# Splitting a weight piece one slot later, with the early weight loads, products and magnitudes moved between slots

### Which function is being tuned?

```python
# q, k, v: (4, 8, 576, 64) f32
scores = scale * np.matmul(q, k.transpose(0, 1, 3, 2))
kth = np.partition(scores, -32, axis=-1)[..., -32:-31]
scores = np.where(scores >= kth, scores, -1e9)
attn = np.exp(scores - scores.max(-1, keepdims=True))
attn = attn / (attn.sum(-1, keepdims=True) + 1e-09)
x = np.matmul(attn, v)          # to (2304 tokens, 512)
h = x @ w_in                    # 512 x 2048
g = h * (1.0 / (1.0 + np.exp(-1.702 * h)))
x = g @ w_out                   # 2048 x 512
a, b = x @ w1, x @ w2           # 512 x 1024 each
y = ((a * b) @ w3) @ w_out2     # 1024 x 1024, 1024 x 512
```

### What was edited?

- The high part of a piece is made on ScalarE one slot after its load is asked for, behind the score copy of that slot, and no longer at the end of the slot of the load. The low part stays in the slot where it was.
- The products of w3 and the second w_out begin in slot 3 and not in slot 4, with one and not two of them in slots 8, 12, 17 (weighing slots) and 20.
- w_in is loaded in four slots and not in two. The magnitudes of w2 are summed before three of the four of w_in, and the last magnitudes come in slot 19 and not in slot 17; the scales follow (those of w1 and w2 in slot 19, that of w_in in slot 23).
- At the start the second w_out and half of w3 are loaded before v and not behind it. The sums, the bound and the first split of the first v come one slot later.
- The load of the first piece waits for five of the magnitudes, and the first high part for all eight column sums.

```diff
--- before.py
+++ after.py
@@ -92,27 +92,28 @@
 
 X2_SPREAD = CT + 1
 
-PRODUCTS_IN_SLOT = {4: 2, 5: 2, 6: 2, 7: 2, 8: 2, 9: 1, 10: 2, 11: 2, 12: 2, 13: 1, 14: 2, 15: 2, 16: 2, 17: 2, 18: 2,
-                    19: 2, 20: 2}
+PRODUCTS_IN_SLOT = {3: 2, 4: 2, 5: 2, 6: 2, 7: 2, 8: 1, 9: 2, 10: 2, 11: 2, 12: 1, 13: 2, 14: 2, 15: 2, 16: 2, 17: 1,
+                    18: 2, 19: 2, 20: 1}
 PRODUCT_SLOTS = [slot for slot, n in PRODUCTS_IN_SLOT.items() for _ in range(n)]
 assert len(PRODUCT_SLOTS) == 4 * WBLK
 
 PRODUCT_COPIES = {PRODUCT_SLOTS[4 * i + 3] + 1: i for i in range(WBLK)}
 W3_LOAD_SLOT, QK_LOAD_SLOT = 2, 3
 W1_LOADS = {4: 0, 5: 1}
-W_IN_LOADS = {6: (0, 1), 7: (2, 3)}
+W_IN_LOADS = {6: (0,), 7: (1,), 8: (2,), 9: (3,)}
 W2_LOADS = {10: 0, 11: 1}
 
 V_LOAD_SLOT = -6
 V_SUM_SLOT = -5
 V_BOUND_SLOT = 1
 V_SPLIT_SLOTS = (3, 6)
-FIRST_V_SUM_SLOT, FIRST_V_BOUND_SLOT = 2, 4
-FIRST_V_SPLIT_SLOTS = (5, 10)
-
-MAGNITUDE_SLOTS = {7: 0, 9: 1, 10: 2, 12: 3, 13: 4, 14: 5, 16: 6, 17: 7}
-SUM_PEAKS = [12, 13, 4, 5, 6, 7, 14, 15]
-W_IN_SCALE_SLOT, AB_SCALE_SLOT = 17, 20
+FIRST_V_SUM_SLOT, FIRST_V_BOUND_SLOT = 3, 5
+FIRST_V_SPLIT_SLOTS = (6, 10)
+
+MAGNITUDE_SLOTS = {8: 0, 9: 1, 11: 2, 13: 3, 15: 4, 17: 5, 18: 6, 19: 7}
+MAGNITUDES = (("w1", 0), ("w1", 1), ("w_in", 0), ("w2", 0), ("w2", 1), ("w_in", 1), ("w_in", 2), ("w_in", 3))
+SUM_PEAKS = [{"w_in": 4, "w1": 12, "w2": 14}[kind] + part for kind, part in MAGNITUDES]
+W_IN_SCALE_SLOT, AB_SCALE_SLOT = 23, 19
 W3O_SCALE_SLOT = 25
 W_OUT_LOAD_SLOTS = {22: 0, 23: 1, 24: 2, 25: 3}
 W_OUT_SUM_SLOTS = {28: 0, 30: 1, 32: 2, 34: 3}
@@ -567,7 +568,7 @@
 
                 wait(sp, piece_low[i % 2], pieces_lowered(i // 2))
                 if i == 0:
-                    sp.wait_ge(magnitudes_set, 8)
+                    sp.wait_ge(magnitudes_set, 5)
                 dst = stage[:, i % 2, :]
                 which, j = piece_of(i)
                 if which == 1:
@@ -618,10 +619,10 @@
 
                 load_q(0, 0)
                 load_k(0, 0)
+                sp.dma_start(wo2[:, :, :], wo2_d.rearrange("(j p) n -> p j n", p=P)).then_inc(w3_loaded[0], 16)
+                load_w3(0)
                 sp.wait_ge(zeros_set, 2)
                 load_v(0)
-                sp.dma_start(wo2[:, :, :], wo2_d.rearrange("(j p) n -> p j n", p=P)).then_inc(w3_loaded[0], 16)
-                load_w3(0)
 
             def step(slot):
                 if slot == 0:
@@ -994,6 +995,7 @@
                 act.wait_ge(piece_loaded[i % 2], 16 * (i // 2 + 1))
                 if i == 0:
                     act.wait_ge(ab_scaled, 1)
+                    act.wait_ge(columns_summed, 8)
                 if i == PIECES:
                     act.wait_ge(second_scaled, 1)
                 if i == STORED:
@@ -1038,12 +1040,13 @@
 
             def set_magnitudes(i):
 
-                if 2 <= i < 6:
+                kind, part = MAGNITUDES[i]
+                if kind == "w_in":
                     act.wait_ge(w_in_loaded, 16 * KD)
-                    src = w_in_whole[:, :, 512 * (i - 2):512 * (i - 1)]
+                    src = w_in_whole[:, :, 512 * part:512 * (part + 1)]
                 else:
-                    act.wait_ge(w1_seen, 32 if i < 2 else 64)
-                    src = weight2[:, :, 512 * (i % 2):512 * (i % 2 + 1)]
+                    act.wait_ge(w1_seen, 32 if kind == "w1" else 64)
+                    src = weight2[:, :, 512 * part:512 * (part + 1)]
                 wait(act, columns_summed, i)
                 act.activation(magnitudes[:, :, :], src, ACT.Abs).then_inc(magnitudes_set, 1)
 
@@ -1056,6 +1059,8 @@
                 high_probs(Tile(slot - 3))
                 exponentials(Tile(slot - 2))
                 copy_scores(Tile(slot + 2))
+                if slot - 1 in SPLIT_SLOTS:
+                    high_piece(SPLIT_SLOTS[slot - 1])
                 for u in before[:-1]:
                     high_gate(u)
                 ready = weighed_in(slot)
@@ -1076,8 +1081,6 @@
                     high_v(*V_SPLITS[slot])
                 if slot in W_OUT_SUM_SLOTS:
                     sum_w_out(W_OUT_SUM_SLOTS[slot])
-                if slot in SPLIT_SLOTS:
-                    high_piece(SPLIT_SLOTS[slot])
                 if slot in MAGNITUDE_SLOTS:
                     set_magnitudes(MAGNITUDE_SLOTS[slot])
                 if slot in PRODUCT_COPIES:
@@ -1227,13 +1230,13 @@
 
             def scale_w_in():
 
-                dve.wait_ge(columns_read, 6)
+                dve.wait_ge(columns_read, 8)
                 bound(peak[:, 1:2], 4, 4)
                 make_scales(peak[:, 1:2], down[:, 1:2], scale[:, 1:2], W_IN_TO_TOP).then_inc(w_in_scaled, 1)
 
             def scale_ab():
 
-                dve.wait_ge(columns_read, 8)
+                dve.wait_ge(columns_read, 5)
                 bound(peak[:, 3:4], 12, 2)
                 bound(peak[:, 4:5], 14, 2)
                 make_scales(peak[:, 3:5], down[:, 3:5], scale[:, 3:5], TO_TOP).then_inc(ab_scaled, 1)
```

### What does the profiler show before the change?

One profiled execution on the slowest core, in us unless ns is written; L12 is line 12 of the kernel. 1 busy time (PEld: TensorE's weight loads), 2 busy tenths in 40 slices (PEclk: granted clock), 3 DMA queues, 4 the chain that ended last, 5 costly groups with the idle time before them and its releaser, 6 DMA issues.

```text
span 1052.3 us, 22059 instructions
## 1 busy us (share of the span) xinstructions
PE 948.0 (90%) x7676; PEld 652.4 (62%) x7676; DVE 859.5 (82%) x1972; ACT 731.4 (70%) x1750; POOL 541.7 (51%) x682
## 2 busy tenths in 40 slices
PE   2878968786767999999999999999999999999998
PEld 0333345454445776777677767776677677787776
DVE  5979988888998999999999999999998999331020
ACT  4878866787877768787977687779876887342122
POOL 1534366577798546544765456546744565422101
PEclk9989998889888999999999999999999999999999
DMA  9985679986565645884467548774656365533365
GB/s 316 254 227 116 140 229 263 254 224 162 112 157 132 163 114 121 207 186 105 109 149 170 109 109 187 190 142 96 159 139 143 92 138 128 131 78 87 96 176 146
DMA packets 252190, 164.50 MB, mean 156 GB/s; under 512 B 196016, under 2 KB 208304, under 8 KB 251568
## 3 DMA queue, kind: packets, MB, share of 16 engines
q1 hardware_dynamic: 252080, 163.10, 62.9%
HBM read 102.76 MB, written 13.11 MB: 110 GB/s over the span
## 4 chain that ended last, share of the span: by engine, by line
PE 51%; DVE 14%; POOL 9%; DMA 9%; ACT 8%; issue 6%; SPq 3%; POOLq 0%; DVEq 0%; ACTq 0%
PE ff_ps L756 40%; PE x_T_ps L710 5%; PE scores_ps L691 4%; DMA probs_T<-prob_rows 3%; POOL prob_rows L1373 3%; DVE search L1118 2%; POOL scores L1371 2%; DVE search L1130 2%; DVE top L1113 2%; DMA piece<-w 2%; DVE top L1121 2%; DVE search L1124 2%; ACT prob_rows L914 2%; SPq L518 1%; PE ff_ps L748 1%
## 5 line engine op out<-in xcount | busy, mean ns | idle before, releaser
L1371 POOL TENSOR_SCALAR scores<-scores,inverse_total 128x576 f32<-128x576 f32 x144 | 107.3, 745 | 322.8 <-ACT prob_rows L914 322.8
L756 PE MATMUL ff_ps<-x_high,w_ring 128*128 128x288 f16 x1024 | 198.8, 286 | 0.3 <-DVE x_low L1283 0.3
L1373 POOL TENSOR_TENSOR prob_rows<-scores,prob_rows 128x576 f16<-128x576 f32 x144 | 185.4, 1287 | 12.0
L691 PE MATMUL scores_ps<-keys,queries 64*64 64x288 f32 (+1 forms) x1280 | 108.0, 443 | 48.6 <-ACT scores L862 39.7
L756 PE MATMUL ff_ps<-x_low,w_ring 128*128 128x288 f16 x512 | 146.4, 286 | 0.0
L756 PE MATMUL ff_ps<-x_T_high,w_in_high 128*128 128x288 f16 x448 | 130.9, 292 | 9.6 <-DVE gate L1154 8.6
L756 PE MATMUL ff_ps<-x_T_high,w_in_low 128*128 128x288 f16 x448 | 130.5, 291 | 0.0
L756 PE MATMUL ff_ps<-x_T_low,w_in_high 128*128 128x288 f16 x448 | 130.5, 291 | 0.0
L756 PE MATMUL ff_ps<-g_high,w_out_high 128*128 128x288 f16 x448 | 128.5, 287 | 0.0
L756 PE MATMUL ff_ps<-g_low,w_out_high 128*128 128x288 f16 x448 | 128.1, 286 | 0.0
L756 PE MATMUL ff_ps<-g_high,w_out_low 128*128 128x288 f16 x448 | 128.1, 286 | 0.0
(11 more groups left out here) (121 smaller groups left out, 2021.8 us busy)
## 6 DMA issues: line engine op xcount, KB each, us to landing
w_ring<-second_weights SPq DMA_DIRECT2D x192, 256.0 KB, 3.1
queries<-q_T SPq DMA_DIRECT2D x32, 288.0 KB, 4.5
keys<-k_T SPq DMA_DIRECT2D x8, 576.0 KB, 6.2
out<-y_out SPq DMA_DIRECT2D x32, 144.0 KB, 2.6
v_rows<-v_rows_in SPq DMA_DIRECT2D x4, 1024.0 KB, 7.3
w_T<-w_T_in SPq DMA_DIRECT2D x2, 2048.0 KB, 15.2
second_weight<-w SPq DMA_DIRECT2D x4, 1024.0 KB, 5.7
w_in_whole<-w_in SPq DMA_DIRECT2D x4, 1024.0 KB, 7.7
```

Of the source, the lines that this page charges most:

```text
L691: last = nc.tensor.matmul(ps[col:col + queries.stop - queries.start, half, 0:HALF], qx[part, t.g, i, queries], kx[part, t.g, i, :], start= ...
L756: last = nc.tensor.matmul(out, stationary[i], moving[j], start=first and n == 0, stop=last_one and n == 2)
L1371: pool.tensor_scalar(row, row, rinv[:, r:r + 1], 1.0, ALU.mult, ALU.mult).then_inc(norm_done, 1)
L1373: pool.tensor_tensor(rows[:, rows_place(t), 1, 0:S], row, rows[:, rows_place(t), 0, 0:S], ALU.subtract).then_inc(prob_low, 1)
```

### How long did it take before?

| | before |
|---|---|
| median of 3 runs | 1056.05 us (1054.28 to 1057.79) |
| the profiled execution | 1054.53 us |
| its span | 1052.3 us |
| PE, DVE, ACT, POOL busy | 948.0, 859.5, 731.4, 541.7 us |
| chain that ended last | PE 51%, DVE 14%, POOL 9%, DMA 9%, ACT 8%, issue 6% |

### Did it help?

Faster: a run takes 1.0% less time than it did.

| | before | after |
|---|---|---|
| median (4 runs each) | 1056.92 us (1054.28 to 1059.0) | 1046.02 us (1044.22 to 1047.08) |
| ratio | | 0.9898, 95% interval 0.988 to 0.9917 |
| the profiled execution, its span | 1054.53, 1052.3 us | 1046.18, 1044.0 us |

What follows compares the result with a forecast made beforehand. TensorE being full from 340 us, the gain was bounded by VectorE's idle time before that. Terms of 3, 4 and 6 us made 13 us: 1056 - 13 = 1043 us, range 1032 to 1055 us.

Steps and rivals of the forecast that it cites:

- The three terms: Gains taken ahead of 340 us: 3 us in 20 to 140 us, 4 in 140 to 240, 6 in 240 to 340.
- All of the effect comes from before 340 us, since TensorE is full behind it: From 340 us on TensorE is busy 698 of 712 us; the change can only bring that stretch's start forward.
- 4 us in 140 to 240 us, since the pieces there wait for bandwidth: VectorE gives back 4 of 16.2 us idle in 140 to 240 us; DMA engines already busy 94% at 257 GB/s.
- 6 us in 240 to 340 us: VectorE gives back 6 of its 9.3 us idle there, as ScalarE's wait for pieces nearly all goes.
- The rule used, that VectorE gives back a share of its idle time: In 140 to 340 us the gain is at most the 25.5 us that VectorE idles, less than ScalarE's 36.8 us wait.
- 3 us in 20 to 140 us for lighter weighing slots and w_in part by part: VectorE gives back 3 of the 10.6 us it idles in 20 to 140 us through these early rearrangements.
- Slower if v lands late behind w3: First weighing starts some 6 us later, nothing gained in 140 to 240 us: about 1062 us; chance of slower 0.11.
- the last term: For 240 to 340 us: VectorE gives back 6 of the 9.3 us it idles there.

### Why was the prediction right, and where it was not?

The prediction was 1043 us, 13 us less than before, with a range of 1032 to 1055 us; measured were 1046.02 us, 10.9 us less (ratio 0.9898, 0.988 to 0.9917). The main cause is the one that was forecast: ScalarE stood in its order at a piece of weight that had been asked for in the same slot. With the high part alone one slot later the kernel took 1050.44 us against 1055.44 us (ratio 0.9949), and ScalarE's wait for the pieces fell from 36.8 to 3.1 us. With the whole change but that it took 1057.15 us against 1055.44 us (ratio 1.0003, 0.9988 to 1.0018): without the later high part nothing is gained. So half of the gain comes from the later high part by itself, and the other half only from it and the rearranged early work together. The three terms that the 13 us were added up from came out less well than the sum.

Point by point; the start of a slot is here the start of its first MAX8 on VectorE, in one profiled execution of each kernel:

- "All of the effect comes from before 340 us, since TensorE is full behind it": right. In the whole change slot 49 begins 7.9 us earlier, of the 8.3 us between the two spans (1052.3 and 1044.0 us). The medians lie 10.9 us apart; the profiled execution before was 2.4 us shorter than its median.
- The terms by their own bounds: 3 us were forecast for 20 to 140 us, 4 for 140 to 240 us and 6 for 240 to 340 us. The whole change is 1.6 us ahead near 140 us (slot 23), 5.2 us near 240 us (slot 36) and 7.9 us near 340 us (slot 49): 1.6, 3.6 and 2.7 us, each uncertain by 1 or 2 us.
- "4 us in 140 to 240 us, since the pieces there wait for bandwidth": right nearly in size. With the later high part alone slots 20 to 29 (124 to 199 us before) took 69.43 us against 74.76 us, 5.3 us less, and what went was idle time of VectorE (10.6 to 5.1 us). The DMA engines, taken as the limit there, were near it and not at it: from 140 to 240 us they went from 257 to 266 GB/s.
- "6 us in 240 to 340 us": the term that was mis-sized. Slots 30 to 47 took 128.17 us before, 128.18 us after the whole change and 128.38 us with the later high part alone; from slot 32, where the first piece of w_in is loaded, the three took 116.10, 113.73 and 113.64 us. The cleanest test is the whole change with the high part of the sixteen pieces of w_in and w_out alone back at the end of the slot of its load: 15.9 us of ScalarE's waiting came back, and slots 32 to 47 took 114.44 against 113.73 us, 0.7 us more. By the medians the later high part of these pieces was worth 3.0 us (1049.01 against 1046.02 us), half of the term, and most of that behind slot 47. VectorE's idle time did fall by 3.5 us from before to the whole change, but its own work grew by 3.5 us (116.54 to 120.06 us), mostly in small instructions that took longer. The rule used, that VectorE gives back a share of its idle time, left out that its instructions can become longer.
- Most of what 240 to 340 us did bring lies in one slot: slot 48 took 7.46 us in place of 9.62 us. The weighing on the chain ran at a mean granted clock of 1.00 and not 0.82 there (2.03 against 3.37 us), which is 1.3 of the 2.2 us; for the rest the weighing began sooner in its slot (4.57 against 5.40 us). With the high part of the last sixteen pieces put back, slot 48 began at 321.55 us as in the whole change (321.56 us), and took 9.27 us, at a clock of 0.82. Nothing shows that the later high part sets this clock: two kernels without it, with only the products or only the magnitudes moved, also had 1.00 in this slot, and measured 1058.0 and 1060.06 us. Whether the slot has the higher clock in every execution was not shown either.
- "3 us in 20 to 140 us for lighter weighing slots and w_in part by part": the lead was there, 4.1 us at slot 19, but not for keeps. At slot 24 the whole change is 0.5 us behind the kernel before. Slots 19 to 23 took 4.6 us longer, and 3.7 us of that is VectorE's own work (29.53 to 33.21 us), in part the reads and the scale of the moved magnitudes; VectorE's work ahead of slot 19 had fallen by 2.0 us. The magnitudes moved alone lose 7.0 us in these slots. Without the later high part nothing of the lead is left at slot 30 (199.14 against 199.11 us); with it, 1.4 us are (193.38 against 194.76 us), and that is little: three kernels with the same program as far as slot 20 began slot 0 up to 2.1 us apart.
- "Slower if v lands late behind w3": did not happen. Slot 10, behind the first weighing, began at 59.96 us against 59.89 us.

So the cause was right, the last term came out at 2.7 us where 6 were forecast, and some 2 us of that lie in a weighing slot that nobody forecast; that the sum still came near is in part luck. What stays open is how the 4.4 us between the later high part alone (1050.44 us) and the whole change (1046.02 us) divide, and why the rearranged work pays only together with it: in the profiled executions 1.4 us are there at slot 30, 0.2 us come until slot 48, 1.8 us in slot 48 and 1.2 us behind it. Adding only the products to the later high part gave 1049.49 us (ratio 0.9931, 0.9909 to 0.9953), which is not told apart from the later high part alone (0.9934 to 0.9963).

### What carries over to other kernels?

A wait that an engine spends in its order is worth at most what the engine behind it stood idle in that same stretch, less what that engine's own work grows by when the two overlap: 15 us of ScalarE's waiting were worth 0.7 us in slots 32 to 47, and some 20 us of it were worth 5.3 us in slots 20 to 29. Measure a lead where the next limit begins and not where the moved work ends, and look whether the work was saved or put off; 5.6 us at slot 19 were nothing at slot 30. And a part of a change that alone brings nothing (1057.15 against 1055.44 us) can still pay on top of another part (1046.02 against 1050.44 us), so parts are tried together as well as singly.

### What did the runs show of the hardware?

Small elementwise instructions of VectorE took longer when they met GpSimd's. Mean ns of the low parts of w_in, before and after (the second number behind the bar); of the eight, one took 1.36 us before and two took 1.54 us after, the others 0.46 to 0.50 us:

```profile
L1289 DVE SCALAR_TENSOR_TENSOR w_in_low<-piece,scale,w_in_high 128x256 f16<-128x256 f32 x8 | 4.7, 582 | 0.0
```

```profile
L1292 DVE SCALAR_TENSOR_TENSOR w_in_low<-piece,scale,w_in_high 128x256 f16<-128x256 f32 x8 | 5.9, 741 | 3.8 <-ACT w_in_high L1010 3.8
```

One of them in the timeline of the kernel after, VectorE's and then GpSimd's, and a later one (start, length, in us):

```profile
254.51 1.54 DVE L1292 SCALAR_TENSOR_TENSOR w_in_low<-piece,scale,w_in_high 128x256 f16<-128x256 f32 x1
...
260.86 0.46 DVE L1292 SCALAR_TENSOR_TENSOR w_in_low<-piece,scale,w_in_high 128x256 f16<-128x256 f32 x1
```

```profile
254.13 1.64 POOL L1406 TENSOR_TENSOR w_in_low<-piece,w_in_high 128x768 f16<-128x768 f32 x1
```

It began 0.38 us behind GpSimd's TENSOR_TENSOR and ended 0.28 us behind its end, 1.54 us for what took 0.46 us in the later one. The Trainium skill, "SBUF — State Buffer", section "SBUF: two separate sides", says that VectorE and GpSimd share one pair of ports as "an exclusive lock, not a bandwidth split", which the one that starts first keeps for its whole instruction, among others against a VectorE instruction with two inputs in SBUF where GpSimd's reads SBUF too. The trace agrees: 1.54 against 0.46 us, and most of the 1.54 us had passed when GpSimd's instruction ended.
